# Moving operands set 64 bytes past the weights' place modulo 128 in SBUF

## What was changed

Three tensors are declared longer: `raw_all` by 48 words (192 bytes for each partition), `att_all` by 96 words (384 bytes), and their counterparts in stage 2, `wi_ab` and `x2_all`, by as much. No slice inside a tensor moves, no instruction is added, and no size of a transfer or of an operand changes. What lies behind `raw_all` or `wi_ab` (`att_all`; `xm_all`) begins 192 bytes later, and what lies behind both (`x1_all`, `act_all`, `g1_all`, `o1_all`; `partial`, `gm_all`, `o2`) 576 bytes later; both are 64 modulo 128. The weights (`w1`; `wo_a`, `wo_b`, `wi_c`, `wi_ab`) stay.

```diff
 UNIT = PT
+LINES = 48
...
             w1 = sb1("w1", 2 * WI_COLS, F32R)
-            raw_all = sb1("raw_all", RAWS * PW)
-            att_all = sb1("att_all", ATT_COLS)
+            raw_all = sb1("raw_all", RAWS * PW + LINES)
+            att_all = sb1("att_all", ATT_COLS + 2 * LINES)
             x1_all = sb1("x1_all", 4 * PW, F32R)
...
         final = cols(sb2("final", 3 * UNIT), 0, 3, UNIT)
-        wi_ab = sb2("wi_ab", 4 * CW, F32R)
+        wi_ab = sb2("wi_ab", 4 * CW + LINES, F32R)
         xm_all = sb2("xm_all", 40 * UNIT, F32R)
-        x2_all = sb2("x2_all", ATT_COLS - 40 * UNIT)
+        x2_all = sb2("x2_all", ATT_COLS + 2 * LINES - 40 * UNIT)
```

## The computation

```python
def reference(q, k, v, alpha, moe_w_in, moe_w_out, moe2_w_in, moe2_w_out):
    y = attn(q, k, v, alpha)         # state = alpha_t * state + k_t v_t^T;  y_t = q_t state
    x = y.transpose(0, 2, 1, 3).reshape(3072, 384)
    h = x @ moe_w_in                 # 384 -> 2048
    g = where(h >= 1, h, where(h <= -1, 0, (h + 1) ** 2 / 4))
    x = g @ moe_w_out                # 2048 -> 384
    h = x @ moe2_w_in
    g = maximum(0.01 * h, h)
    return g @ moe2_w_out
```

## Where the time went without the edit

| | |
|---|---|
| time, median of 3 runs | 909.53 us (907.41 to 909.58) |
| the profiled execution: time, and its span | 907.27 us, 905.4 us |
| TensorE matmul busy | 884.9 us (98% of the span), 8976 matmuls |
| TensorE weight loads busy | 868.2 us (96%), 8976 loads |
| VectorE, ScalarE, GpSimd busy | 607.9, 430.0, 290.9 us (67%, 47%, 32%) |
| granted TensorE clock, mean | 0.996 |
| chain of work that ended last | TensorE 90%, VectorE 5%, ScalarE 3% |

### One profiled run, no edit

One profiled execution on the slowest core, in us unless ns is written; L12 is line 12 of the kernel. 1 busy time (PEld: TensorE's weight loads), 2 busy tenths in 40 slices (PEclk: granted clock), 3 DMA queues, 4 the chain that ended last, 5 costly groups with the idle time before them and its releaser, 6 DMA issues.

```text
span 905.4 us, 21807 instructions
## 1 busy us (share of the span) xinstructions
PE 884.9 (98%) x8976; PEld 868.2 (96%) x8976; DVE 607.9 (67%) x1016; ACT 430.0 (47%) x783; POOL 290.9 (32%) x263
## 2 busy tenths in 40 slices
PE   5899999999999999999999999999999999999997
PEld 5899999999999999999999989999999999999997
DVE  7976666666666666664534377687777777776765
ACT  4533333333433333333324466566566566565563
POOL 4774555554455555544423310000000000000000
PEclk9999999999999999999999999999999999999999
DMA  8622344444433333333302794554455555544630
GB/s 300 221 81 83 117 138 140 168 139 150 145 118 135 117 135 123 141 100 118 114 34 105 245 380 160 193 173 159 163 188 193 166 185 185 166 146 152 192 106 35
DMA packets 33218, 138.30 MB, mean 153 GB/s; under 512 B 3680, under 2 KB 3680, under 8 KB 23904
## 3 DMA queue, kind: packets, MB, share of 16 engines
q1 hardware_dynamic: 25056, 70.85, 22.7%
q0 software_dynamic: 8064, 66.06, 21.4%
HBM read 108.59 MB, written 28.31 MB: 151 GB/s over the span
## 4 chain that ended last, share of the span: by engine, by line
PE 90%; DVE 5%; ACT 3%; issue 1%; DVEq 0%; ACTq 0%
PE hid L911 24%; PE acc L923 22%; PE att L951 18%; PE acc L951 9%; PE hid L951 8%; PE att L1080 4%; PE att L1056 3%; PE att L1067 1%; ACT gm_all L546 1%; PE att L1043 1%; ACT g_in_all L529 1%; DVE g_in_all L766 1%; DVE att_all L643 0%; DVE gm_all L782 0%; DVE g_in_all L769 0%
## 5 line engine op out<-in xcount | busy, mean ns | idle before, releaser
L911 PE MATMUL hid<-x_all,w 128*128 128x256 f32 x1728 | 226.8, 285 | 4.8 <-DVE w L710 3.1
L911 PEld LDWEIGHTS hid<-x_all,w 128*128 128x128 f32 x1728 | 212.5, 189 | 12.2 <-issue 9.4
L401 POOL TENSOR_TENSOR g_all<-act_all,g_all 128x512 fp32r<-128x512 f32 x96 | 146.6, 1527 | 236.5 <-ACT g_all L474 235.4
L923 PE MATMUL acc<-g_all,w 128*128 128x256 f32 x1728 | 222.2, 282 | 0.0
L923 PEld LDWEIGHTS acc<-g_all,w 128*128 128x128 f32 x1728 | 212.1, 188 | 0.0
L700 DVE TENSOR_TENSOR hid<-hid,act_all 128x512 f32<-128x512 f32 x96 | 67.1, 699 | 168.7 <-ACT act_all L467 168.7
L951 PE MATMUL att<-xm_all,wi_ab 128*128 128x256 f32 x1056 | 153.3, 284 | 2.5 <-ACT partial L578 1.6
L467 ACT ACTIVATE act_all<-hid,half_bias 128x512 f32<-128x512 f32 x96 | 66.1, 688 | 171.2 <-PE hid L911 171.2
L951 PEld LDWEIGHTS att<-xm_all,wi_ab 128*128 128x128 f32 x1056 | 137.6, 191 | 4.2 <-ACT partial L578 3.1
L474 ACT ACTIVATE g_all<-act_all 128x512 fp32r<-128x512 f32 x96 | 60.6, 632 | 109.2 <-DVE act_all L705 109.0
L529 ACT ACTIVATE g_in_all<-g_in_all 128x256 f32<-128x256 f32 x144 | 59.8, 415 | 84.5 <-DVE g_in_all L833 51.1
(11 more groups left out here) (103 smaller groups left out, 1127.4 us busy)
## 6 DMA issues: line engine op xcount, KB each, us to landing
wi_ab<-mixed_weights POOLq DMA_DIRECT2D x32, 1152.0 KB, 5.6
mixed_weights<-raw_all SPq DMA_DIRECT2D x16, 1152.0 KB, 6.9
wi_c<-mixed_weights POOLq DMA_DIRECT2D x16, 1152.0 KB, 5.6
raw_all<-w_dram SPq DMA_DIRECT2D x32, 384.0 KB, 5.9
att_all<-alpha_dram SPq DMA_DIRECT2D x24, 258.5 KB, 3.0
att_all<-k_dram SPq DMA_DIRECT2D x24, 256.0 KB, 2.6
att_all<-q_dram SPq DMA_DIRECT2D x24, 256.0 KB, 3.7
att_all<-v_dram SPq DMA_DIRECT2D x24, 256.0 KB, 4.1
```

The costliest lines, as they stand in the source:

```text
L401: nc.gpsimd.tensor_tensor(g_lo[:, G % GB, :], g_f[:, G % 2, :], g_hi[:, G % GB, :].bitcast(F32), ALU.subtract).then_inc(g_lo_ready, 1)
L911: last = nc.tensor.matmul(hid[:, G % 2, sub * PT:(sub + 1) * PT], wt[:, f, sub * P:(sub + 1) * P], x[:, part % 2, f, :], start=(f == 0 and ...
L923: last = nc.tensor.matmul(acc[:, o, 0:PT], wt[:, sub, o * P:(o + 1) * P], g[:, G % GB, sub * PT:(sub + 1) * PT], start=(j == 0 and sub == ...
```

## Measured

The edit saved 2.4% of the run time.

| | before | after |
|---|---|---|
| median | 908.7 us (907.41 to 909.58, 4 runs) | 886.87 us (886.15 to 888.14, 4 runs) |
| ratio | | 0.9762, 95% interval 0.9743 to 0.9782 |
| profiled execution: time, span | 907.27 us, 905.4 us | 886.37 us, 884.6 us |
| mean granted clock | 0.996 | 0.997 |

A forecast was written before the change was run, and what follows sets the result against it. The prediction took TensorE to bound both stages; 1 ns off each of 6624 matmuls, 6.6 us, gave 903 us, with a range of 879 to 914 us.

The forecast's parts named there:

- TensorE bounds both stages, so each nanosecond of a matmul is paid at the end: Both stages: TensorE is busy 99.8 us and more of each 100 us of stage 2; each nanosecond is worth 6.6 us.
- Some 12 ns of each matmul are not streaming, and part may come from the load and the stream meeting in one place of SBUF: 6624 matmuls of both stages: 12 ns each beyond streaming, about 79 us; the change acts only on a part from such meeting.
- the 106.7 ns that were counted for the stream: Each matmul in both stages: 256 columns streamed at 2.4 GHz, one column a cycle, take 106.7 ns.
- The likeliest gain is about 1 ns of the 12, 6.6 us: Both stages: 6624 matmuls each get 1 ns shorter, 6.6 us, giving 903 us; chance of faster 0.45.
- All operands had the same place modulo 128: Weights and moving operands before the change: same place modulo 128, so a steady loss in every matmul would look alike.
- VectorE has room: Stage 2: VectorE is busy 75 to 76 us of each 100 us, leaving room for any of the forecast gains.
- At a distance of 64 the load and the stream may meet more often, 922 us: Every matmul: the streams, until now in step, meet more often, costing 2 ns each, 922 us; chance of slower 0.18.

## Afterwards

### Why the prediction was right in its direction and wrong in its size

**The main cause.** What counts is the distance in SBUF, modulo 256 bytes, between the weights of a matmul and its moving operand (the columns that it streams). By the declared sizes it was 128, and 0 for the moving operand of the second layer's products up; the change set it to 192 for all operands of both layers. A matmul fell from 118.6 to 115.8 ns in stage 1 (the attention and the first layer) and from 118.8 to 114.2 ns in stage 2 (the second layer). That is 9.3 and 14.5 us, of which 3 us were given back around the attention and in waits.

That it is the distance is shown from both sides: with weights and moving operands both moved by 64 bytes the kernel took 907.59 us, ratio 1.0005; with the moving operands left at their old place modulo 128 and the weights moved by 64 it took 892.29 us, ratio 0.9834. With the moving operands moved by whole 128 bytes and the weights left it took 910.87 us, so a shift as such gives nothing.

How the distance costs time is shown in part. Every matmul loads its own 128x128 weights while the matmul before it streams, and the load alone keeps a matmul from being faster than 111.7 ns: with 192 columns instead of 256 in the second layer that is what one took, at the old distances and at the new ones alike, and with half the weights as well it took 90 ns. So the distance acts on what comes on top of 111.7 ns when 256 columns are streamed: 7.2 ns before, 2.5 ns after. Whether it draws out the load or the change from one matmul to the next is not shown. The load queue speaks for the second: with 256 columns a load begins 2 to 5 ns after the start of the matmul before it, as if it waited for that one, and it does so too in the run with half the weights, where the load is hardly the limit; only with 192 columns and whole weights does it begin later (mostly 19 to 24 ns), as loads that follow one another without a break would.

The Trainium skill, "SBUF — State Buffer", section "Who interferes with whom", gives TensorE two independent read ports, one for the moving operand and one for the weight load, and says that TensorE never waits on anyone. On the two ports the runs differ: with the same instructions and only the distance between its two operands changed, a matmul cost 3 to 5 ns less of 119, and the measurement decides.

**Point by point.**

- *TensorE bounds both stages, so each nanosecond of a matmul is paid at the end.* Right. 23.8 us came off the matmuls that follow one another and 20.8 us off the span.
- *Some 12 ns of each matmul are not streaming, and part may come from the load and the stream meeting in one place of SBUF.* Right in kind: part of them hangs on the places in SBUF. But the 106.7 ns that were counted for the stream are not the only floor: the load kept a matmul at 111.7 ns with a shorter stream beside it. By that, an estimate, some 7 ns of the old 118.8 ns were there to be had and the rest was not.
- *The likeliest gain is about 1 ns of the 12, 6.6 us.* This is the step that failed, a term mis-sized by a guess: measured were 2.8 ns in stage 1 and 4.6 ns in stage 2, some 3.7 ns over both. No row of before gave the size of 1 ns. The forecast of 903 us missed 886.87 us by 16 us; the range of 879 to 914 us held it.
- *All operands had the same place modulo 128.* True, and not the distinction that counts. Modulo 256 they stood at 128 and at 0. With all moving operands at 64 modulo 256, which is also 64 modulo 128, the kernel took 899.83 us, under half of the gain. The prediction knew of no difference between 64 and 192, so the rest of the gain, some 13 us by the ratios 0.9907 and 0.9762, came by luck.
- *VectorE has room.* Right. It is busy for 78 us of 100 in stage 2 now. Only at 90 ns a matmul, with half the weights and a quarter of the columns left out, did TensorE wait for another engine in every period, 31 us for ScalarE.
- *At a distance of 64 the load and the stream may meet more often, 922 us.* This did not happen: with all moving operands at 64 the kernel was faster than before. Slower distances exist all the same: with the moving operand of the second layer's products up at 64 and all others at 0 the kernel took 913.33 us, ratio 1.0063.

The Trainium skill, "TensorE: Matmul & The Clock Gate", section "LDWEIGHTS (loading the stationary operand)", puts a load at its columns divided by 1.2 in ns, 107 ns for 128 columns by estimate. The 111.7 ns that remain with a shorter stream bear this out to 5 ns; had the prediction set that price beside its 106.7 ns for the stream, it would have seen two nearly equal limits instead of one limit and an excess.

**What stays open.** At 64 and at 192 a matmul takes 113 or 118 ns, the same two values; only the share of the short one differs, 7 and 17% of the two stages at 64, 46 and 82% at 192 in the changed kernel. In its trace the spacing is set when TensorE resumes after a gap, and it stays for hundreds of matmuls, so part of the lead of 192 over 64 may lie in the gaps: stage 1 at 192 had 67% in the run with the weights moved. Why 192 comes out at 113 ns more often, where the load and the stream meet, and whether with 256 columns the load or the stream sets the pace, no run shows.

### What to carry to other kernels

Where every matmul loads new float32r weights and streams for about as long as the load takes, look at the distance between weights and moving operands in SBUF: here 192 modulo 256 bytes was the best of the four tried and, in stage 1, 0 the worst (114.8 to 115.8 ns a matmul and 119.9 ns). The step from 128 and 0 to 192 gave 2.4% of the kernel for a few hundred bytes of padding. Set the distance for each pair of operands, since a tensor whose size is an odd multiple of 128 shifts all that lies behind it. Read the pace from starts, and before calling the rest above the stream a fixed cost, cut the columns in one run and the weights in another: if the pace hardly moves with fewer columns, the load is a floor close below. That does not yet say which of the two paces the uncut kernel; when the loads begin, beside the matmul before them, is a further sign.

### What the runs showed of the hardware that was not expected

- The pace is sticky. In the changed kernel a wait of 0.19 us at 707.43 us was followed by 498 matmuls at 117 to 119 ns, each with the same operands and distances as those at 113 ns before it, until the next gap. In stage 1, from 56 to 390 us, the blocks behind the attention scores ran at 118 ns and those behind the attention output at 113 ns, again and again. An estimate from the means: with every layer matmul at 113.4 ns the kernel would lose another (115.8 - 113.4) x 3456 + (114.2 - 113.4) x 3168 = 11 us.
- With 192 columns instead of 256 the mean pace of stage 2 no longer hung on the distance: the spacings of 117 ns and more vanished at distances of 192, and the means at old and new distances agreed to 0.1 ns, though at the old ones 10% of the starts were still 116 or 117 ns apart.
- A common shift of both operands by 64 bytes changed nothing, down to the counts of single spacings: 1072 starts of stage 2 were 120 ns apart before and 1069 with the shift.
